# Ranks by a scan and two products, one fold per expert, and the stores' bound in a register, in the convolution stage of a two-mixture kernel

## The diff under test

Ranks: `pick` is laid out bucket by bucket, nine columns for each, with a column of zeros first. VectorE makes running sums over each bucket's tiles with one scan (`sums`, started afresh where `goes_on` is 0), and TensorE needs one product with `before` and one with `ones` instead of nine products. The ninth column of each bucket gives the group's total for `carry`.

Fold: an expert's w2 is loaded as three pieces of 512 columns; the third holds the last 64 rows of both halves of F, one under the other. `gates2` is laid out so that three products into one bank give both halves, half one in columns 0 to 7 and half two in columns 8 to 15. Four turns, one reading by ScalarE, one high part and one low part follow per expert, in every second step, instead of once per half in every step.

Stores: the bound of the indirect stores of the stage (`CL * CAP - 1`) is put into a GpSimd register once, ahead of the steps, and each store is given the register. The fill products in `logits` stay.

```diff
@@ -103,7 +103,10 @@
         takes = sb("takes", [P, TG, 2])
         den = sb("den", [P, TG, 2])
         inv = sb("inv", [P, TG, 2])
-        pick = sb("pick", [P, (TG + 1) * CL], BF16)
+        SUMS = CL * (TG + 1)
+        pick = sb("pick", [P, SUMS + 1], BF16)
+        sums = sb("sums", [P, SUMS], BF16)
+        goes_on = sb("goes_on", [P, SUMS], BF16)
         place = sb("place", [P, TG * CL])
         idx = sb("idx", [TP, 4, TG], I32)
         carry = sb("carry", [P, CL])
...
@@ -133,8 +136,8 @@
         xt = sb("xt", [P, 3 * UNIT], F32R)
         hid_hi = sb("hid_hi", [P, FT, UNIT], F32R)
         hid_lo = sb("hid_lo", [P, FT, UNIT], F32R)
-        w2_turned = [sb(f"w2_turned{i}", [P, 2, F]) for i in range(2)]
-        gates2 = unit_all[:, 0:2 * P].rearrange("p (c j) -> p c j", c=2)
+        w2_turned = [sb(f"w2_turned{i}", [P, 3, F // 2]) for i in range(2)]
+        gates2 = unit_all[:, 0:3 * P].rearrange("p (c j) -> p c j", c=3)
         w_fold = sb("w_fold", [P, E, FT, 2, E], F32R)
         kept = sb("kept", [P, SUBS, ROW])
         rows1 = sb("rows1", [P, SUBS, ROW])
...
@@ -218,42 +221,46 @@
                 sp.wait_ge(fold_ready, e * 2 - 2)
                 passed(sp)
             src = w2_t[bass.ds(e, 1), :, :] if not isinstance(e, int) else w2_t[e:e + 1, :, :]
-            sp.dma_start(w2_turned[half][:, 0, :], src[0, 0:DA, :]).then_inc(turned_loaded[half], 16)
-            sp.dma_start(w2_turned[half][0:DB, 1, :], src[0, DA:D, :]).then_inc(turned_loaded[half], 16)
-
-        def fold(pe, bank, h, e, half, part):
-
-            if part == 0:
-                pe.wait_ge(turned_loaded[half], (e // 2 + 1) * 32 if isinstance(e, int) else (e - half) * 16 + 32)
-            if not (isinstance(h, int) and h == 0):
-                pe.wait_ge(fold_lo_done, h)
-            c = slice(part * F // 2, (part + 1) * F // 2)
-            nc.tensor.matmul(bank[:, :], gates2[:, 0, :], w2_turned[half][:, 0, c], start=True, stop=False)
-            nc.tensor.matmul(bank[:, :], gates2[:, 1, :], w2_turned[half][:, 1, c], start=False, stop=True).then_inc(fold_ready, 1)
-
-        def fold_read(act, bank, h):
-            act.wait_ge(fold_ready, h + 1)
+            sp.dma_start(w2_turned[half][:, 0:2, :], src[0, 0:DA, :].rearrange("p (a c) -> p a c", a=2)).then_inc(turned_loaded[half], 16)
+            for part in range(2):
+                sp.dma_start(w2_turned[half][part * DB:(part + 1) * DB, 2, :], src[0, DA:D, part * F // 2:(part + 1) * F // 2])\
+                  .then_inc(turned_loaded[half], 16)
+
+        def fold(pe, bank, e, half):
+
+            pe.wait_ge(turned_loaded[half], (e // 2 + 1) * 48 if isinstance(e, int) else (e - half) * 24 + 48)
+            if not (isinstance(e, int) and e == 0):
+                pe.wait_ge(fold_lo_done, e * 2)
+            for part in range(3):
+                mm = nc.tensor.matmul(bank[:, :], gates2[:, part, :], w2_turned[half][:, part, :], start=(part == 0), stop=(part == 2))
+            mm.then_inc(fold_ready, 2)
+
+        def fold_read(act, bank, e):
+            act.wait_ge(fold_ready, e * 2 + 2)
             nc.scalar.activation(fold_t[:, :], bank[:, :], ACT.Copy).then_inc(fold_out, 1)
 
-        def fold_turn(pe, bank, h):
-
-            pe.wait_ge(fold_out, h + 1)
+        def fold_turn(pe, bank, e):
+
+            pe.wait_ge(fold_out, e + 1)
             for q in range(FT // 2):
-                mm = nc.tensor.matmul(bank[:, q * P:(q + 1) * P], fold_t[:, q * P:(q + 1) * P], ident[:, :], start=True, stop=True, is_transpose=True)
+                mm = nc.tensor.matmul(bank[:, q * P:(q + 1) * P], fold_t[:, q * P:(q + 1) * P], ident[:, :],
+                                      start=True, stop=True, is_transpose=True)
             mm.then_inc(fold_back, 1)
 
-        def folded(e, part, lo):
+        def folded(e, lo):
             at = slice(e, e + 1) if isinstance(e, int) else bass.ds(e, 1)
-            return w_fold[:, at, part * (FT // 2):(part + 1) * (FT // 2), lo, :].rearrange("p o f j -> p (o f) j")
-
-        def fold_hi(act, bank, h, e, part):
-            act.wait_ge(fold_back, h + 1)
-            nc.scalar.activation(folded(e, part, 0), bank[:, :].rearrange("p (f c) -> p f c", c=P)[:, :, 0:E], ACT.Copy).then_inc(fold_hi_done, 1)
-
-        def fold_lo(dve, bank, h, e, part):
-            dve.wait_ge(fold_hi_done, h + 1)
-            nc.vector.tensor_tensor(folded(e, part, 1), bank[:, :].rearrange("p (f c) -> p f c", c=P)[:, :, 0:E],
-                                    folded(e, part, 0).bitcast(F32), ALU.subtract).then_inc(fold_lo_done, 1)
+            return w_fold[:, at, :, lo, :].rearrange("p o (a q) j -> p (o a) q j", a=2)
+
+        def turned_back(bank):
+            return bank[:, :].rearrange("p (q c) -> p q c", c=P)[:, :, 0:2 * E].rearrange("p q (a j) -> p a q j", a=2)
+
+        def fold_hi(act, bank, e):
+            act.wait_ge(fold_back, e + 1)
+            nc.scalar.activation(folded(e, 0), turned_back(bank), ACT.Copy).then_inc(fold_hi_done, 1)
+
+        def fold_lo(dve, bank, e):
+            dve.wait_ge(fold_hi_done, e + 1)
+            nc.vector.tensor_tensor(folded(e, 1), turned_back(bank), folded(e, 0).bitcast(F32), ALU.subtract).then_inc(fold_lo_done, 2)
 
         def put_fold(pool, slot, e):
             at = slice(e, e + 1) if isinstance(e, int) else bass.ds(e, 1)
...
@@ -488,6 +490,8 @@
                 nc.gpsimd.memset(before[:, :], 1.0)
                 nc.gpsimd.memset(gates2[:, :, :], 0.0)
                 nc.gpsimd.memset(pick[:, :], 0.0)
+                link(nc.gpsimd.memset(goes_on[:, :], 1.0))
+                nc.gpsimd.memset(goes_on[:, :].rearrange("p (c u) -> p c u", u=TG + 1)[:, :, 0:1], 0.0)
                 nc.gpsimd.memset(pick1[:, :], 0.0)
                 nc.gpsimd.memset(empty[:, :, :], 0.0)
                 nc.gpsimd.memset(rows1[:, :, :], 0.0)
...
@@ -517,6 +521,8 @@
                 store_rows(pool, no_place, sent, buckets, sent_done_of[0])
                 store_rows(pool, no_place, sent[:, :, 0:D], out, sent_done_of[1])
 
+                last_row = pool.to_reg(CL * CAP - 1)
+
                 def scatter(i, b, k):
 
                     pool.wait_ge(dest_done, i + 1)
...
@@ -524,7 +530,7 @@
                     for t in range(TG):
                         pool.indirect_dma_start(out=buckets, out_offset=bass.IndirectOffsetOnAxis(ap=idx[:, k, t:t + 1], axis=0),
                                                 in_=rows[:, k, t, :], in_offset=None,
-                                                bounds_check=CL * CAP - 1, oob_is_err=False).then_inc(scattered[k], 16)
+                                                bounds_check=last_row, oob_is_err=False).then_inc(scattered[k], 16)
                     if isinstance(i, int) and i < 2:
                         for q in range(i * N_UP, (i + 1) * N_UP):
                             pool.wait_ge(w_hi, q + 1)
...
@@ -583,11 +589,8 @@
                 def ranks(i, b, k):
 
                     pe.wait_ge(pick_done, i + 1)
-                    mm = nc.tensor.matmul(p_rank[:, 0:(TG + 1) * CL], before[0:TP, :], pick[0:TP, :], start=True, stop=False)
-                    for s in range(1, TG + 1):
-                        mm = nc.tensor.matmul(p_rank[:, s * CL:(TG + 1) * CL], ones[0:TP, :], pick[0:TP, 0:(TG + 1 - s) * CL],
-                                              start=False, stop=(s == TG))
-                    mm.then_inc(rank_done, 1)
+                    nc.tensor.matmul(p_rank[:, 0:SUMS], before[0:TP, :], pick[0:TP, 1:SUMS + 1], start=True, stop=False)
+                    nc.tensor.matmul(p_rank[:, 0:SUMS], ones[0:TP, :], sums[0:TP, :], start=False, stop=True).then_inc(rank_done, 1)
 
                 ones_wide = ones[:, :].unsqueeze(1).to_broadcast([P, 4, P])
                 pe.wait_ge(mod_f_done, 1)
...
@@ -631,22 +634,22 @@
                     if not static or i >= 3:
                         ranks(i - 2, b, (k - 2) % GB)
                     conv(i, b, k, 2)
+                    if k % 2:
+                        fold(pe, p_fold, folds(i, b, k), k // 2)
                     if past:
-                        fold(pe, p_fold, *halves(i, b, k))
                         logits(i - 1, b, (k - 1) % GB, 0)
                     conv(i, b, k, 3)
                     if past:
                         logits(i - 1, b, (k - 1) % GB, 1)
-                        fold_turn(pe, p_fold, i - 1)
+                    if k % 2:
+                        fold_turn(pe, p_fold, folds(i, b, k))
 
                 steps(pe, step)
                 transpose(NG - 1, B - 1, GB - 1, 0)
                 transpose(NG - 1, B - 1, GB - 1, 1)
                 ranks(NG - 2, B - 1, GB - 2)
-                fold(pe, p_fold, NG - 1, E - 1, 1, 1)
                 logits(NG - 1, B - 1, GB - 1, 0)
                 logits(NG - 1, B - 1, GB - 1, 1)
-                fold_turn(pe, p_fold, NG - 1)
                 ranks(NG - 1, B - 1, GB - 1)
 
             def scalar(act):
...
@@ -721,23 +724,21 @@
```

(41 more changed lines are left out.)

## The program it belongs to

```python
def _attn_ref(x, weight):                    # x 4 x 3584 x 192, weight 8 x 7
    ...                                      # w = softmax of weight over the taps
    x_unf = x_pad[:, idx, :].reshape(B, S, K, H, group)
    out = np.einsum('hk,bskhg->bshg', w, x_unf)

def _moe_ref(x, w_skip, w_gate, w1, w2):     # 14336 rows, 8 experts, 192 -> 1024 -> 192
    out = x.copy()
    do_compute = x @ w_skip > 0
    xc = x[do_compute]
    logits = xc @ w_gate
    e_idx = np.argmax(logits, axis=1)
    ...                                      # gate_w: softmax probability of e_idx
    for e in range(E):
        mask = e_idx == e
        h = np.maximum(xc[mask] @ w1[e], 0.0)
        y[mask] = gate_w[mask, None] * (h @ w2[e])
    out[do_compute] = xc + y

def _moe2_ref(x, modality_id, w_gate, modality_bias, w1, w2):
    logits = x @ w_gate + modality_bias[modality_id]
    e_idx = np.argmax(logits, axis=1)
    ...
    for e in range(E):
        mask = e_idx == e
        h = np.maximum(x[mask] @ w1[e], 0.0)
        out[mask] = gate_w[mask, None] * (h @ w2[e])
```

## The kernel as it stood

| what | value |
|---|---|
| time, median of 3 runs | 1160.09 us (1156.91 to 1161.67) |
| the profiled execution's own time | 1158.6 us |
| its span | 1156.8 us |
| mean granted TensorE clock | 0.975 of full |
| PE busy | 1085.9 us (94%), 8405 matmul instructions |
| DVE, ACT, POOL busy | 668.6, 457.5, 468.1 us |

### Profiler output for the unedited kernel

How to read it: one execution, slowest core, us unless ns; L and a number is a source line. 1 busy time by engine, 2 the same in 40 slices (tenths; PEclk the granted TensorE clock), 3 DMA queues, 4 the chain that set the end, 5 groups by cost and what they waited for, 6 DMA issues and landing times.

```text
span 1156.8 us, 26941 instructions
## 1 busy us (share of the span) xinstructions
PE 1085.9 (94%) x8405; PEld 1053.1 (91%) x8406; DVE 668.6 (58%) x1951; ACT 457.5 (40%) x864; POOL 468.1 (40%) x584
## 2 busy tenths in 40 slices
PE   5879998588999999999989999999999999999996
PEld 5777787488999999999989999999999999999996
DVE  4566677768677887787765444444444444444444
ACT  2434343144454455455334333333333333333333
POOL 5476576634233442443434333223333323332224
PEclk9898999789999999999999999999999999999998
DMA  6754563445332423332153111111111111111110
GB/s 151 188 158 140 146 181 91 140 114 142 100 115 64 121 70 105 116 99 77 52 165 107 42 39 42 39 42 42 42 38 39 42 42 42 42 39 40 40 42 22
DMA packets 85360, 97.16 MB, mean 84 GB/s; under 512 B 26706, under 2 KB 76198, under 8 KB 85330
## 3 DMA queue, kind: packets, MB, share of 16 engines
q1 hardware_dynamic: 68714, 67.08, 22.3%
q0 software_dynamic: 15072, 28.47, 7.7%
q10 hardware_dynamic: 1544, 1.26, 0.3%
HBM read 64.59 MB, written 33.96 MB: 85 GB/s over the span
## 4 chain that ended last, share of the span: by engine, by line
PE 79%; DVE 6%; DMA 5%; issue 4%; POOL 3%; ACT 1%; SPq 0%; ACTq 0%; POOLq 0%; DVEq 0%
PE banks L1163 35%; PE banks L1176 22%; PE banks L1172 10%; DMA buckets<-rows,idx 3%; POOL buckets L525 2%; DVE valid L1354 2%; PE banks L553 2%; PE banks L1155 1%; PE banks L1153 1%; DMA stage<-in_w 1%; PE banks L232 1%; PE banks L1152 1%; PE banks L231 1%; DMA ahead<-buckets 1%; PE banks L578 1%
## 5 line engine op out<-in xcount | busy, mean ns | idle before, releaser
L1163 PE MATMUL banks<-xt,w_up 128*128 128x256 f32 x3600 | 449.0, 283 | 4.6 <-issue 3.3
L1163 PEld LDWEIGHTS banks<-xt,w_up 128*128 128x128 f32 x3600 | 445.3, 189 | 6.2 <-issue 6.2
L1176 PE MATMUL banks<-w_dn,hid_hi 128*128 128x384 f32 (+1 forms) x1440 | 436.4, 366 | 2.1 <-DVE hid_lo L1412 1.1
L1285 ACT ACTIVATE hid_hi<-banks 128x512 fp32r<-128x512 f32 x360 | 214.9, 598 | 492.0 <-PE banks L1163 491.9
L1172 PE MATMUL banks<-w_dn,hid_lo 128*128 128x192 f32 (+1 forms) x1440 | 357.0, 256 | 0.0
L1412 DVE SCALAR_TENSOR_TENSOR hid_lo<-banks,hid_hi 128x512 fp32r<-128x512 f32 x360 | 244.9, 690 | 162.6 <-ACT hid_hi L1285 158.4
L1172 PEld LDWEIGHTS banks<-w_dn,hid_lo 128*128 128x128 f32 x1440 | 274.5, 191 | 0.0
L1176 PEld LDWEIGHTS banks<-w_dn,hid_hi 128*128 128x128 f32 x1440 | 271.1, 188 | 2.4 <-DVE hid_lo L1412 1.2
L371 POOL DMA_INDIRECT out<-y_both,idx x114 | 112.1, 983 | 242.8 <-DVE y_both L1406 211.8
L1083 POOL TENSOR_TENSOR split<-ahead,split 128x256 fp32r<-128x256 f32 x91 | 62.6, 688 | 261.7 <-ACT split L1274 261.7
L525 POOL DMA_INDIRECT buckets<-rows,idx x128 | 121.6, 950 | 72.0 <-DVE idx L847 36.8
(11 more groups left out here) (208 smaller groups left out, 1127.6 us busy)
## 6 DMA issues: line engine op xcount, KB each, us to landing
ahead<-buckets SPq DMA_DIRECT2D x92, 202.0 KB, 2.4
x_in<-in_x SPq DMA_DIRECT2D x16, 672.0 KB
stage<-in_w SPq DMA_DIRECT2D x11, 768.0 KB, 6.9
kept<-buckets SPq DMA_DIRECT2D x33, 202.0 KB, 2.5
stage<-in_w SPq DMA_DIRECT2D x11, 512.0 KB, 3.8
stage<-in_w SPq DMA_DIRECT2D x22, 256.0 KB, 4.9
w_turned<-in_w_t SPq DMA_DIRECT2D x8, 512.0 KB
buckets<-empty SPq DMA_DIRECT2D x14, 202.0 KB, 3.1
```

The source lines that it names most:

```text
L1163: mm = nc.tensor.matmul(o, w_up[:, slot, w, f * P:(f + 1) * P], xt[:, a * UNIT:(a + 1) * UNIT], start=(m == 0), stop=(m == len(terms) - 1))
L1176: mm = nc.tensor.matmul(p_y[:, t, 0:2 * COLS], hid_hi[:, f, c], w_dn[:, slot, f, :, 0:COLS], start=(f == 0), stop=(f == FT - 1))
L1285: nc.scalar.activation(hid_hi[:, 2 * b:2 * b + 2, :], p_h[:, b % HB, :].rearrange("p (f c) -> p f c", f=2), ACT.Relu).then_inc(hi_done, 1)
```

## Measured

New time over old: 1.0090, so slower.

The changed kernel took 1169.41 us (median of 10 runs, 1163.68 to 1176.11) against 1160.20 us before (1156.91 to 1161.67): ratio 1.0090, 95% interval 1.0062 to 1.0119. It is slower, where faster was forecast. Ratios compare undisturbed runs only, and can differ a little from the ratio of two medians.

The account below looks back on a forecast made before the run. The prediction took GpSimd's indirect stores, their landing and the path to the row numbers to bound the convolution stage. Savings of 9 (register) and 6 (TensorE) less 2 (VectorE) made 13 us, so 1147 us, range 1135 to 1157.

Parts of the forecast that it names:

- What bounds the stage: Convolution stage: GpSimd's indirect stores every 1.25 us set the pace, with their landing and the path to row numbers; two groups about 23 us.
- the sum: Whole forecast for the convolution stage: 9 + 6 - 2 = 13 us saved, so 1147 us.
- The register, 9 us saved: GpSimd's indirect stores: loading the bound leaves each store, about 0.07 us of the 0.30 in front, 128 stores, about 9 us.
- TensorE's shorter work, 6 us saved: Ranks and fold ahead of dest: fewer products and turns shorten GpSimd's waits by about 1 us in six pairs, 6 us.
- VectorE, 2 us lost: Between hot and ranks: one more operation, the scan of 144 elements, 0.3 to 0.6 us a group, perhaps 2 us in all.
- The forecast's way to a slower kernel: Convolution stage: scan and strided reads lengthen the row-number path 0.5 us a group, TensorE's clock drops; about 1167 us, chance 0.07.

## Afterwards

### Why the prediction was wrong

The main cause of the measured outcome is that the loads of the fold's weights now fall on the stores that the next step waits for. The convolution stage runs in rounds of two groups; in each, one step waits until the stores of four groups before have landed. Before, even steps waited (from 80 us on). In the changed kernel the odd ones do, and the loads, issued behind the even steps, leave within 1 us of the last (eighth) store of the awaited group. From 85 us on its landing took 6.7 to 8.5 us, against 5.5 to 6.3 before. With the same loads issued one step later the changed kernel took 1162.84 us (ratio 1.0034 instead of 1.0090), and the landing 5.0 to 5.4 us in the chain. By the ratios that is 6.5 of the 10.4 us lost (0.56% of 0.90%). Taken away, the loads are worth 9.9 us to the changed kernel and 3.7 to the kernel before, which gives the same 6 us (there SyncE's waits for the fold go too).

The remaining 4 us, 0.34% with the loads moved and 0.37% without loads on either side, come from the fold and VectorE's operations; their shares were argued, not isolated. Nor was it isolated what moves the wait to the odd steps. The fold does it in every trace in which it stands in one step ahead of the logits, but two more VectorE operations in the kernel before also did it, in part.

Point by point:

- **What bounds the stage** was read rightly: stores of 1.25 us, their landing, and the path to the row numbers. But the sum took the landing as fixed, a term at nothing without a reason. It is the largest single growth in a round, 1.8 of 3.3 us, and with it 6.5 of the 10.4 us lost. This is the step that made the kernel slower.
- **The register, 9 us saved: nothing.** The forecast took 0.07 us off each of 128 stores. The gap in front of a store was 0.30 us and is 0.30 us. This was the largest term of the sum of 13 us, an estimate that no row split off.
- **TensorE's shorter work, 6 us saved: not on the path.** The forecast counted 1 us in each of six pairs of groups for fewer products in ranks and fold. TensorE's shorter ranks wait for VectorE's scan (22.4 us in 13 waits, against 8.1 in three). And the sum took the fold's work of two steps together, while only that of the waiting step is on the path. That step held half a fold, four matmul records in 1.7 to 3.4 us, and now holds a whole one, six in 3.6 to 4.3 us. At full clock the six take 2.58 us. In the round shown TensorE had stood idle for 4.0 us ahead of it (2.6 before), and its granted clock was 0.50, the lower of its two levels, from 153.0 to 154.7 us. The Trainium skill, "TensorE: Matmul & The Clock Gate", Part 1, says that an idle array is granted half clock until it has been busy again; the fold's two lengths agree. With the fold and the register alone changed the kernel took 1168.54 us (ratio 1.0080).
- **VectorE, 2 us lost: about 4 us.** The scan was foreseen (458 ns), the strided write of `pick` was not priced (728 ns instead of 298). Together they add 0.9 us between the hot column and the ranks. The kernel before with 0.72 us of unused operations put there took 1162.51 us (ratio 1.0034, 1.0008 to 1.0061), and part of that may have come through late landings, which its trace shows too. The Trainium skill, "SBUF — State Buffer", under the DMA port swizzle, says that accesses which each cross to a new 16-byte line pay a penalty; elements 18 bytes apart do, and the trace agrees, though no run tried another stride.
- **The forecast's way to a slower kernel** (1167 us, chance 0.07) named VectorE's longer path and a lower clock. Both came: the granted clock from 75 to 195 us was 0.93 and is 0.87. So the measured 1169.41 us lies near its number, but by luck in part: the landing, which it didn't name, cost more than VectorE's path. What the clock cost was not isolated; with the loads moved it was 0.90.

The costs don't add: with only the new ranks (and the register) the ratio was 1.0061, with only the new fold (and the register) 1.0080, with all 1.0090. The changed kernel with the fold's products moved behind the logits gave 1.0062, an interval that overlaps the changed kernel's, and there ScalarE waited only 7.1 us in all for landings. So late landings explain the changed kernel as it stands, and not every slow variant of it.

Three windows behind the clock (us; PE, PEld, DVE, ACT, POOL busy; then PEclk, DMA share, GB/s), of the kernel before, the changed one, and the changed one with the loads moved:

```profile
75.00:195.00 120.00, 108.19 (x799) 91.13 (x797) 81.36 (x287) 46.97 (x101) 77.93 (x83) 0.93 0.51 143
```
```profile
75.00:195.00 120.00, 96.08 (x630) 80.41 (x630) 81.92 (x262) 41.40 (x87) 70.99 (x76) 0.87 0.49 137
```
```profile
75.00:195.00 120.00, 106.55 (x710) 91.68 (x710) 93.78 (x299) 46.03 (x96) 81.15 (x87) 0.90 0.56 153
```

### What to carry to other kernels

When a stage runs in rounds and one step of a round waits for a transfer, write down which other transfers are issued in the microsecond around the awaited one before work is moved between steps: moving work can move the wait, and with it a load onto the awaited store. Count a saving only in the step that waits; gathering two small pieces into one step makes the sum smaller and that step longer. A layout that saves products is paid for where it is written. And a saving that no row of the profile splits off, as the register's here, belongs into the range and not into the sum.

### What the runs showed of the hardware

- An indirect store of 112 rows took 0.94 us on GpSimd and 0.30 us in front, with the bound as a constant or in a register.
- How long the last indirect store of a group took to land, from its issue, depended on what else was issued beside it. In the chains of all kernels from 60 to 200 us, with 768 KB of loads issued within 1.2 us of it, 13 such stores took 6.2 to 8.5 us, on average 7.3. With these loads 9 to 10 us ahead, 13 took 5.0 to 6.9, on average 5.9, and without them eight took 5.0 to 7.4, on average 5.7. The last store of the whole stage took 2.5 to 2.8 us in the three chains of the kernel before, the changed one and the one with the loads moved. The Trainium skill, "DMA: Bandwidth & Descriptors", on queues, rings and completion order, says that each DMA engine takes turns between the queues that have work. A store that shares engines with a load would then land later, as here; no trace shows the single engines.
- A bf16 operand with one element in 18 bytes cost TensorE 421 ns for 144 columns instead of 239, and VectorE 728 ns to write 128 elements instead of 298; VectorE's read of PSUM with a stride of 36 bytes was as fast as the dense one (283 and 282 ns).
